# Attention, top-2 experts and a dense mixture on one core: when later tiles' rows are gathered, and dummy transposes on PE

## The diff under test

1. **Rows over eleven steps.** The rows of tiles 6 to 17 are scaled after `h_hi_d` of the steps listed in `scaled` and combined by DVE between the outputs of `accumulate` at the same steps. Pairs 3, 4 and 5 are turned after `up(2)`, `up(4)` and `up(7)` in place of `up(1)` to `up(3)`. `pair_lo` is cut into `pair_plain` and `pair_lo`, `pair_hi` and `sums_hi` signal in halves.
2. **Every step on DVE.** `hidden` takes the outputs of the step before as an argument; output 0 is worked off ahead of the last two `low`.
3. **POOL and ACT.** `w1_of` becomes `w1_sums`, which no longer waits for `up`, and `w1_lows`; the wait for `up` moves to ACT's `w1_high`.
4. **Start of the last stage.** POOL waits for 44 stores counted; ACT counts those of the tiles that did not run (`act.Else`). Step 0's products are in another order, with three of them ahead of the wait for the sums.
5. **Dummy transposes** (`keep_busy`) of the identity into a free bank: 48 ahead of the first expert tile, 48 ahead of the first `x2_turn`, 12 behind each of the six.

```diff
--- before.py
+++ after.py
@@ -217,7 +217,7 @@
...
-            def w1_of(n, par, turn, used):
-
+            def w1_sums(n, par, turn):
                 pool.wait_ge(w1_in[par], 16 * turn)
-                pool.wait_ge(up_ps, used)
                 weight_sums(n, par).then_inc(wsum_ok, 1)
+
+            def w1_lows(n, par):
                 pool.wait_ge(w1_hi, n - 1)
                 w1_low(par)
...
-            tail = [load_code(pool, j) for j in range(SURE_TILES, TILES_B)]
-            pool.wait_ge(y_out[0], 16 * SURE_TILES // 2)
-            pool.wait_ge(y_out[1], 16 * SURE_TILES // 2)
-            for j in range(SURE_TILES, TILES_B):
-                with pool.If(tail[j - SURE_TILES] // 16 % 2 > 0):
-                    pool.wait_ge(y_out[j % 2], 16 * (j // 2 + 1))
+            for i in range(2):
+                pool.wait_ge(y_out[i], 16 * TILES_B // 2)
             for n in range(BT):
                 fetch(n)
 
-            pool.wait_ge(x2T_ps, BT)
-            for n in range(BT, BT + 3):
-                fetch(n)
-            w1_of(2, 0, 2, 6)
-            pool.wait_ge(x2_ok, BT + 2)
-            fetch(BT + 3)
-            w1_of(3, 1, 2, 12)
-            pool.wait_ge(x2_ok, BT + 4)
...
-            with pool.Fori(1, 6) as g:
-                solo_visits(g)
-
...
+
+            for n in range(2, SOLO + 2):
+                if n == 2:
+                    pool.wait_ge(x2T_ps, BT)
+                    for r in range(BT, BT + 3):
+                        fetch(r)
+                w1_sums(n, n % 2, n // 2 + 1)
+                if n == SOLO + 1:
+                    pool.wait_ge(x2_ok, 2 * BT + 5)
+                    pool.wait_ge(x2T_ps, 2 * BT + 1)
+                    fetch(2 * BT + 5)
+                w1_lows(n, n % 2)
+                if n == 3:
+                    pool.wait_ge(x2_ok, BT + 2)
+                    fetch(BT + 3)
+                if n == 5:
+                    pool.wait_ge(x2_ok, BT + 4)
+                    fetch(BT + 4)
+                if n == 7:
...
+                if n > 2:
+                    w2_of(n - 1, (n - 1) % 2)
+                if n == 9:
+                    pool.wait_ge(x2T_ps, 2 * BT)
+                    for r in range(2 * BT, 2 * BT + 3):
+                        fetch(r)
             with pool.Fori(1, UNITS // 2) as g:
-                w1_of(UNITS + 2 * g, 0, g + 9, 24 * g + 84)
+                w1_sums(UNITS + 2 * g, 0, g + 9)
+                w1_lows(UNITS + 2 * g, 0)
                 w2_of(UNITS + 2 * g - 1, 1)
-                w1_of(UNITS + 2 * g + 1, 1, g + 9, 24 * g + 96)
+                w1_sums(UNITS + 2 * g + 1, 1, g + 9)
+                w1_lows(UNITS + 2 * g + 1, 1)
                 w2_of(UNITS + 2 * g, 0)
             w2_of(VISITS - 1, 1)
...
+            def keep_busy(dst, times):
+
+                for _ in range(times):
+                    pe.transpose(dst[:, 0:P], ident[:, :], ident[:, :])
...
+            pe.wait_ge(xs_out[(NT - 3) % XS], 32 * len(range((NT - 3) % XS, NT, XS)))
+            keep_busy(bank[5], 48)
             x_turn(0, 0)
             up(0, 0)
...
             pe.wait_ge(y_ok, TILES_B)
+            keep_busy(bank[7], 48)
             for n in range(BT):
                 x2_turn(n)
-            pe.wait_ge(x2_sum_hi, 3)
+                keep_busy(bank[7], 12)
+
+            pe.wait_ge(x2_hi, 6)
+            pe.wait_ge(x2_plain, 3)
+            pe.wait_ge(w1_ok, 1)
+            product(0, 0, A11, B11, bank[0]).then_inc(up_ps, 1)
+            product(0, 0, A22, T4, bank[4])
+            pe.wait_ge(m1_ok, 1)
+            product(0, 0, A12, B21, bank[0], first=False)
+            pe.wait_ge(x2_sum_hi, 6)
             pairs_read(3)
-            pe.wait_ge(w1_ok, 1)
-            up(0, 0, 0)
-
-            for n in range(1, 4):
+            product(0, 0, S2, T2, bank[1]).then_inc(up_ps, 1)
+            product(0, 0, S3, T3, bank[2]).then_inc(up_ps, 1)
+            product(0, 0, S1, T1, bank[3]).then_inc(up_ps, 2)
+            pe.wait_ge(cx, 3)
+            product(0, 0, S4, B22, bank[3], first=False).then_inc(up_ps, 1)
+
+            turns = {2: 3, 4: 4, 7: 5}
+            for n in range(1, 8):
                 pe.wait_ge(w1_ok, n + 1)
-                pairs_read(n + 1 if n > 1 else 3)
+                if n - 1 in turns:
+                    pairs_read(turns[n - 1] + 1)
                 up(n, n % 2, 0)
-                pair_turn(n + 2)
+                if n in turns:
+                    pair_turn(turns[n])
                 pe.wait_ge(w2_ok, n)
                 down(n - 1, (n - 1) % 2, (n - 1) % 2)
...
                     y_store(g, u)
-                else:
-                    with act.If(codes[u] // 16 % 2 > 0):
-                        y_store(g, u)
+                    return
+                with act.If(codes[u] // 16 % 2 > 0):
+                    y_store(g, u)
+                with act.Else():
+
+                    act.wait_ge(y_out[u % 2], 16 * (j // 2))
+                    act.sem_inc(y_out[u % 2], 16)
...
                     act.wait_ge(x2_lo, i)
                 act.copy(sx[:, 3, :, :], quarters(2 * i)[:, 0, :, :])
...
+                act.copy(x2o[:, blk, A22, 0, :, cols(i)], quarters(2 * i)[:, 1, :, :]).then_inc(x2_hi, 1)
+                act.wait_ge(x2T_ps, 2 * i + 2)
+                act.copy(x2o[:, blk, 0:2, 0, :, cols(i)], quarters(2 * i + 1)).then_inc(x2_hi, 1)
...
+                act.wait_ge(x2_sum, 4 * i + 3)
+                act.copy(x2o[:, blk, S1:S3, 0, :, cols(i)], sx[:, 0:2, :, :]).then_inc(x2_sum_hi, 1)
                 act.wait_ge(x2_sum, 4 * i + 4)
-                act.copy(x2o[:, (i // 3) % 2, S1:OPS, 0, :, cols(i)], sx[:, :, :, :]).then_inc(x2_sum_hi, 1)
+                act.copy(x2o[:, blk, S3:OPS, 0, :, cols(i)], sx[:, 2:4, :, :]).then_inc(x2_sum_hi, 1)
...
+            def w1_high(n, par, used):
+
 
                 act.wait_ge(wsum_ok, n - 1)
+                act.wait_ge(up_ps, used)
...
-            h_hi_d(0, 0)
-            for n in range(BT, BT + 3):
-                scale_first(n)
-            w1_high(2, 0)
-            scale_first(BT + 3)
-            h_hi_d(1, 1)
-            pair_copy(3)
-            pair_hi(3)
-            sums_hi(3)
-            w1_high(3, 1)
-            scale_first(BT + 4)
-            w2_high(0, 2, BT)
-            scale_first(BT + 5)
-            h_hi_d(2, 0)
-            pair_copy(4)
-            pair_hi(4)
-            sums_hi(4)
...
+            scaled = {1: (6, 7), 3: (8, 9), 5: (10,), 6: (11,), 9: (12, 13), 10: (14, 15), 11: (16,), 15: (17,)}
+            turned = {2: 3, 4: 4, 7: 5, 15: 6, 16: 8}
+            for s in range(SOLO):
+                h_hi_d(s, s % 2)
+                if s in turned:
+                    pair_hi(turned[s])
+                    sums_hi(turned[s])
+                for n in scaled.get(s, ()):
+                    scale_first(n)
+                w1_high(s + 2, s % 2, 6 * s + 6)
+                if s:
+                    w2_high((s + 1) % 2, (s + 1) // 2 + 1, BT * s)
...
+
+                dve.wait_ge(x2_hi, 2 * i + 1)
                 a21 = sx[:, 3, :, :]
                 dve.tensor_tensor(sx[:, 0, :, :], a2[:, 1, :, :], a21, ALU.add).then_inc(x2_sum, 1)
+                dve.wait_ge(x2_hi, 2 * i + 2)
...
+            def pair_lo(i):
+                blk = (i // 3) % 2
+                dve.wait_ge(x2_sum_hi, 2 * i + 1)
+                dve.tensor_tensor(x2o[:, blk, S1:S3, 1, :, cols(i)], sx[:, 0:2, :, :],
+                                  x2o[:, blk, S1:S3, 0, :, cols(i)].bitcast(F32), ALU.subtract)
+                dve.wait_ge(x2_sum_hi, 2 * i + 2)
+                dve.tensor_tensor(x2o[:, blk, S3:OPS, 1, :, cols(i)], sx[:, 2:4, :, :],
+                                  x2o[:, blk, S3:OPS, 0, :, cols(i)].bitcast(F32), ALU.subtract).then_inc(x2_lo, 1)
...
-            def hidden(s, buf):
...
                 dve.tensor_tensor(both, both, bank[3][:, 0:HALF], ALU.add).then_inc(cx, 1)
+                if outputs:
+                    outputs(0)
                 dve.wait_ge(hD_hi, 4 * s + 3)
                 low(buf, 0, HALF, three)
                 dve.wait_ge(hD_hi, 4 * s + 4)
                 low(buf, 1, 0, both)
-
-            def accumulate(s, b, e, behind, first=0, end=BT):
-
-                for t in range(first, end):
+                if outputs:
+                    for t in range(1, BT):
+                        outputs(t)
+
+            def accumulate(s, b, e, behind, extras={}):
+
+                def output(t):
                     to, p = acc[:, (b + 1) % 2, t, :], probn[:, BT * b + t, bass.ds(e, 1)]
                     dve.wait_ge(yD_ps, BT * s + t + 1)
                     if behind:
@@ -1619,72 +1613,55 @@
                                                  op0=ALU.mult, op1=ALU.add).then_inc(acc_ok, 1)
                     else:
                         dve.tensor_scalar(to, bank[5 + t % 3][:, :], p, None, ALU.mult).then_inc(acc_ok, 1)
+                    if t in extras:
+                        extras[t]()
+
+                return output
...
```

(24 more changed lines are left out.)

154 lines of the change are left out of this document (37 added, 117 removed).

## What the kernel has to compute

```python
def _moe_ref(x, w_gate, w_noise, noise, w1, w2):        # N, D, E, F = 2304, 512, 8, 1024
    ...
    top2 = np.argpartition(-noisy_logits, 2, axis=1)[:, :2]
    ...
            h = np.maximum(x[mask] @ w1[e], 0.0)
            out[mask] += top2_w[mask, k, None] * (h @ w2[e])

def _moe2_ref(x, domain_probs, w1, w2):                 # E = 4
    p = domain_probs / (domain_probs.sum(-1, keepdims=True) + 1e-09)
    for e in range(E):
        h = np.maximum(x @ w1[e], 0.0)
        out += p[:, e:e + 1] * (h @ w2[e])
```

## The kernel as it stood

| | us |
|---|---|
| median of 3 runs | 1496.77 (1495.77 to 1503.64) |
| profiled execution, its time | 1504.66 |
| its span | 1502.6 |
| PE busy (matmuls) | 1373.0 (91%) |
| DVE busy | 717.5 (48%) |
| POOL busy | 647.4 (43%) |
| ACT busy | 398.0 (26%) |
| mean granted TensorE clock | 0.956 |

### One profiled run, no edit

The page is one execution under the profiler, slowest core; times in us unless marked ns, Lnnn a source line. Parts: engine busy times, 40 slices in busy tenths (PEclk is TensorE's granted clock), DMA queues, the critical chain, the costliest instruction groups (busy, mean ns, idle before and its releaser), DMA issues.

```text
span 1502.6 us, 22621 instructions
## 1 busy us (share of the span) xinstructions
PE 1373.0 (91%) x6969; PEld 1206.9 (80%) x6970; DVE 717.5 (48%) x1287; ACT 398.0 (26%) x734; POOL 647.4 (43%) x421
## 2 busy tenths in 40 slices
PE   6884799999999999954589999889999999999999
PEld 5884688888888888844469999779898989989897
DVE  5657422222222222215466666676666565665655
ACT  2443122222222222213233333332222222222311
POOL 1226357275382662724446667633332234222320
PEclk9887799999999999976789999999999999999999
DMA  9737233242332422222212213220010000100002
GB/s 272 254 108 277 73 127 115 82 154 84 112 130 74 151 98 98 85 86 77 72 55 70 70 56 113 92 90 28 29 56 28 28 28 28 55 28 28 14 0 84
DMA packets 64105, 131.86 MB, mean 88 GB/s; under 512 B 4984, under 2 KB 22520, under 8 KB 63992
## 3 DMA queue, kind: packets, MB, share of 16 engines
q1 hardware_dynamic: 45432, 86.79, 17.1%
q0 software_dynamic: 6528, 22.42, 4.8%
q10 hardware_dynamic: 12096, 22.03, 4.3%
HBM read 106.57 MB, written 28.84 MB: 90 GB/s over the span
## 4 chain that ended last, share of the span: by engine, by line
PE 45%; DVE 3%; issue 2%; POOL 1%; ACT 1%; DMA 1%; DVEq 0%; POOLq 0%; ACTq 0%
PE banks L851 24%; PE banks L824 21%; DMA acc<-y_sorted,y_pos_int 1%; POOL unit_w_ops L487 1%; DVE hD L1580 1%; DVE acc L1618 0%; POOL acc L526 0%; DVE x_ops L1576 0%; DVE acc L1551 0%; DVE x_sums L1562 0%; ACT block_sums L1123 0%; ACT hD L1129 0%; DVE x_sums L1565 0%; DVE x_sums L1563 0%; ACT acc L1095 0%
## 5 line engine op out<-in xcount | busy, mean ns | idle before, releaser
L851 PE MATMUL banks<-unit_w,hD 128*128 128x512 f32 x1728 | 405.8, 392 | 7.9 <-DVE acc L1618 6.2
L824 PE MATMUL banks<-x_ops,unit_w_ops 128*128 128x384 f32 x2016 | 368.4, 340 | 37.8 <-ACT block_sums L1123 29.0
L824 PEld LDWEIGHTS banks<-x_ops,unit_w_ops 128*128 128x128 f32 x2016 | 359.5, 192 | 43.9 <-ACT block_sums L1123 30.3
L851 PEld LDWEIGHTS banks<-unit_w,hD 128*128 128x128 f32 x1728 | 322.5, 188 | 78.5 <-DVE acc L1618 10.1
L1618 DVE SCALAR_TENSOR_TENSOR acc<-banks,prob_norm,acc 128x512 f32<-128x512 f32 x270 | 199.0, 747 | 95.0 <-PE banks L851 91.7
L748 PE MATMUL banks<-expert_w,xT 128*128 (+1 forms) x960 | 234.1, 400 | 1.6 <-DVE xT L1405 1.6
L774 PE MATMUL banks<-expert_w,hT 128*128 (+1 forms) x960 | 226.0, 391 | 2.8 <-issue 2.8
L774 PEld LDWEIGHTS banks<-expert_w,hT 128*128 128x128 f32 x960 | 181.3, 189 | 40.7 <-issue 3.0
L748 PEld LDWEIGHTS banks<-expert_w,xT 128*128 128x128 f32 x960 | 180.7, 192 | 39.5 <-issue 1.9
L1518 DVE COPY y_rows<-banks 128x512 f32<-128x512 f32 x40 | 27.6, 691 | 338.9 <-PE banks L774 338.9
L544 POOL TENSOR_TENSOR expert_w<-raw_weights,zeros 128x2048 f32 x28 | 100.8, 3600 | 191.6 <-PE banks L774 173.6
(11 more groups left out here) (177 smaller groups left out, 1202.7 us busy)
## 6 DMA issues: line engine op xcount, KB each, us to landing
raw_weights<-in_w SPq DMA_DIRECT2D x32, 1024.0 KB
raw_weights<-in_w1b SPq DMA_DIRECT2D x32, 512.0 KB, 3.4
raw_weights<-in_w2b SPq DMA_DIRECT2D x32, 512.0 KB, 3.2
x_rows<-x_sorted ACTq DMA_DIRECT2D x44, 256.0 KB, 2.6
y_sorted<-y_rows ACTq DMA_DIRECT2D x40, 256.0 KB, 2.0
out<-acc SPq DMA_DIRECT2D x18, 256.0 KB, 2.0
qT<-in_q SPq DMA_DIRECT2D x3, 1152.0 KB, 16.5
kv_half<-in_k SPq DMA_DIRECT2D x5, 576.0 KB, 11.6
```

What stands on the lines that cost most here:

```text
L824: mm = pe.matmul(dst[:, 0:HALF], w1o[:, par, st, b, c, :], x2o[:, blk, a, mv, c, :], start=(first and t == 0), stop=(t == 5), skip_group_c ...
L851: mm = pe.matmul(bank[5 + t % 3][:, :], hD[:, buf, st, c, P * t:P * t + P], w2o[:, par, mv, D * c:D * c + D], start=(n == 0), stop=(n == 3 ...
```

## Expected

PE was busy 91% of the span, so only its waits and half-clock matmuls could give time back. Gains of 29.1 + 2.7 + 5 + 0.4 = 37 us off the 1496.77 median gave 1460 us, range 1447 to 1474.

## Measured

New time over old: 0.972, so faster.

The changed kernel takes **1455.14 us** (median of 4 runs, 1451.80 to 1457.75) against 1496.27 us of the kernel before beside it (4 runs, 1491.55 to 1503.64): ratio 0.972, 95% interval 0.967 to 0.977. I had said 1460 us, 1447 to 1474. The profiled execution took 1452.9 us, its span 1451.2.

A forecast was written before the change was run, and what follows sets the result against it.

The forecast's parts named there:

- Rows over eleven steps: `up(1)` to `up(8)`: of 36.0 us lost, 6.9 stay at three pairs; gain 29.1 us, bounds 27 and 33.
- Start of the last stage: Second `combine` to `up(1)` 26.5 us, 4.2 less, against a first gather 1.5 later; gain 2.7 us, bounds -1.5 and 5.
- (a): Room at `up(1)` is used up, PE waits 3 to 10 us at steps 1 and 2; 1470 to 1482, chance 0.18.
- (c): Nothing comes of it: the gather's wait moves whole to another step; 1490 to 1503 us, chance 0.04.
- DVE's two halves of the sums: In steps with a pair, they come while POOL writes its low halves and are held 1.2 us a pair.
- the waits for output banks: In steps with a pair, PE waits about 1.1 us for output banks, as before.
- The room at `up(1)`: ACT's copy done at +29.5, needed by PE at +30.8; it fits by 1.3 us, the narrowest place found.
- First gather: Behind ACT's last store, ACT walks twelve branches and two table loads first; the gather comes 1.5 us later.
- End of the first block: Waits for the combines of tiles 12 to 17 shrink; gain 5 us of 6.4, bounds 3 and 7.
- First expert tile: Only the half microsecond of a faster first turn reaches the second tile; gain 0.4 us, bounds -1.5 and 1.
- Steady steps: Steps without a pair: output 0 moves ahead of two `low`, POOL's low halves begin earlier; nothing gained.
- Rival (b): Every step pays: both `low` are held, PE waits 1.6 us in each of 47 steps; 1535 us, chance 0.04.

The follow-up runs named there:

- those of the second: The changed kernel measured again without an edit, beside the kernel before: 1458.41 us (6 runs), ratio 0.9745 (0.971 to 0.978).

## Afterwards

### Why the prediction was right, term by term

**Rows over eleven steps: right.** 29.1 us forecast, 147.1 - 115.8 = 31.3 measured, 28.1 when the edit alone is taken back. No long wait took the old one's place, so rivals (a) and (c) are out. The 2.2 us are the pairs: I left 2.3 us on each; step 2 lost 17.73 - 15.53 - 0.8 = 1.4. (Of the eight short waits of the earlier trace rows, 6.2 us, which I named for this stretch, four lie in it; the other four stand behind `up(8)`.) DVE's two halves of the sums were held as forecast (1.31 and 1.22 us where 0.68 is usual, 1.2 together), but the waits for output banks were 0.4 us, not 1.1: `down` took 8.75 us in place of 8.36, and the next `up` waited 0.88. The room at `up(1)` was 1.3 us by my count: the copy ended at 698.56 and was needed at 695.96 + 24 x 0.178 = 700.2, so it was 1.7. Giving up the earlier sums used it and 0.25 us more.

**Start of the last stage: wrong.** The step of the prediction that failed is the one that said the 48 dummies "end about when the first rows are there; twelve dummies behind a turn [...] fit between turns", and so cost nothing. They ended in time. But with them the first two turnings reached ACT 8.3 us late, and `up(1)` came 695.96 - 661.33 = 34.6 us after the second `combine`, where I had 26.5. All nine profiles here with 48 short dummies ahead of the turnings of the last stage have these waits, 7.5 to 9.0 us in sum; none of the four without has any. My sum for what is left of the stretch was good: with five long dummies it is 687.64 - 661.28 = 26.4 us. The sixth turning's part, 686.04 - 683.80 = 2.24 us from the last pair's sums to `up(0)`, was 2.2 in the forecast.

**First gather: right.** 1.5 us later forecast, 5.55 - 4.20 = 1.35 measured, and given back by GpSimd's own tests. By the figure of the Trainium skill ("Advanced Engine Details and Errata", "Control Flow Timing") it would have been near 0.5 us, an estimate; the measurement decides. POOL's first gather and its last weight sum:

```profile
652.28 0.99 POOL L526 DMA_INDIRECT acc<-y_sorted,y_pos_int  x1 [34.17 <-ACTq L1094]
...
693.31 0.74 POOL L474 TENSOR_TENSOR weight_sums<-weight_sums,raw_weights 128x256 f32<-128x256 f32 x1
```

**End of the first block: right, too small.** 5 us forecast, 157.7 - 146.1 = 11.6 measured. I had added the waits of 0.78, 0.75, 1.01 and 3.88 us and left out what stands behind them: the 18 matmuls after the 3.88 us ran at 1.2 GHz for part of their 5.79 us (3.2 at 2.4 GHz, so 2.6 us), and in the steps of pairs 6 and 8 PE waited 1.04 and 1.06 us for a bank, which are gone. These two were among the eight of the earlier trace rows. I had counted the clock for the two long waits of the start and not for this one. In the nine profiles with the lower clock in step 16 the gain is about 10.1 us or less.

**First expert tile: nothing, as good as forecast** (0.4). The first 24 matmuls took 8.13 us, at a granted clock of 0.68, though the dummies had ended only 3.7 us before the first turning; the second tile's 6.72 in place of 8.17. It doesn't reach the path by more than the stretches vary.

**Steady steps: nothing forecast, 0.6 us lost** in 493. Rival (b) is out. Line L1569 on DVE, which is L1580 of the earlier trace rows, is still held now and then when both operands are in SBUF (up to 2757 ns) and never otherwise; the rule of the Trainium skill ("SBUF — State Buffer", "Who interferes with whom") fits this too, and no wait of PE in plain steps follows from it.

```profile
L1569 DVE SCALAR_TENSOR_TENSOR hD<-block_sums,hD x144: 540/552/2757, 693.7 to 1434.5; 128x384 fp32r<-128x384 f32 x144
L1569 DVE SCALAR_TENSOR_TENSOR hD<-banks,hD x48: 544/556/558, 694.4 to 1431.1; 128x384 fp32r<-128x384 f32 x48
```

**The sum** came out at 37 us forecast and 41.1 by the medians of the first comparison, 36.7 by those of the second, 38 by the stretches that the change touches. Part of the agreement is luck: the start was 8 us worse, the two others 2 and 7 us better.

### What to carry to other kernels

When an in-order engine waits for a transfer with urgent work queued behind it, move the transfer's use to a later step before making anything faster: that was 28 of the 41 us, without an instruction less. Behind each long wait of PE add the matmuls that then run at half clock; it is a term of its own. Before you fill PE's idle time with dummies, look at who waits for the next real result: here 48 short ones, with gathers under way, cost 7 us ahead of `up(0)`, while five long ones cost nothing and gave the clock. Against none at all, dummies gained 2.0 to 2.7 us behind it.

### What the hardware did that I had not expected

48 transposes of 128 columns, executed one behind another (7.2 to 7.4 us) while twelve gathers were under way, delayed by 7.5 to 9.0 us the moment at which ScalarE went on with the results of the turnings behind them. (In the changed kernel the DMA engines were busy for 0.57 of the time beside the 48 and 0.70 in the 8 us from 660.) Moving ScalarE's code didn't change it, nor did a loop in place of 48 copies; 9 or 5 long matmuls over 9.9 or 6.6 us didn't do it. So it isn't where the code lies, nor how long TensorE is busy. Few against many, and matmul against transpose, were changed together in those runs, so which of the two counts is not shown.

The delay ends when the gathers do. In eight of the nine profiles the last of the held copies starts 17.07 to 17.22 us after the first gather (669.40 - 652.28 = 17.12 in the changed kernel), in the ninth 16.33, whether it is the first copy or the third. With GpSimd's tests the 48 began 1.28 us behind the first gather and not beside it, and still it is 675.59 - 658.50 = 17.09. It is also when the twelve transfers end: in all nine the DMA engines are still busy for 0.37 to 0.75 of the half microsecond from 16.5 us behind the first gather, and for at most 0.15 of the next one. The 48 ahead of the first expert tile fit this. They ran beside the scatter (DMA share 0.70 from 132 to 140 us), but it was over when the first turning was due (0.21 from 140 to 144): that turning ended at 144.34, and ScalarE went on at 144.37. No run took the gathers away from beside the 48 of the last stage.

What holds the signal isn't settled: the profile names no instruction for it. The Trainium skill ("NOTIFIC — the notification-queue block", "Overflow: three behaviours, one of which stalls the engine") says that the block that writes trace records pushes back on its producers when its own pipeline is full. That a burst of short instructions beside busy DMA engines brings this about is a guess of mine; no run here shows it.

Open too is a loss of 1.5 us right behind a short wait, of which I have no cause. In five of the twelve profiles of kernels with rows over eleven steps `up(1)` took 9.1 us in place of 7.5, behind a wait of 1.3 to 1.5 us (a granted clock of 0.83 over 687 to 697 us with five long dummies). It isn't the kind of dummy: both runs with long ones have it, but so have the short ones with GpSimd's tests, the 48 alone (though not the 48 from a loop), and one of the two runs with none. In step 16 nine of thirteen have a like loss.
